# Attention, experts and gated layer on one core: another order of a pair's step on TensorE, ScalarE and VectorE

**Trace summary.** How to read it: one execution, slowest core, us unless ns; L and a number is a source line. 1 busy time by engine, 2 the same in 40 slices (tenths; PEclk the granted TensorE clock), 3 DMA queues, 4 the chain that set the end, 5 groups by cost and what they waited for, 6 DMA issues and landing times. The chain is left out here.

```text
span 1116.8 us, 21996 instructions
## 1 busy us (share of the span) xinstructions
PE 1092.9 (98%) x7296; PEld 966.4 (87%) x7297; DVE 765.9 (69%) x1410; ACT 602.0 (54%) x1445; POOL 361.3 (32%) x361
## 2 busy tenths in 40 slices
PE   8999999999899899999999999999999999999997
PEld 7666666666699899999999899999999999999997
DVE  7888888887876556565657875575579674673762
ACT  6878787878756455564656742341444443441440
POOL 6988999897521011101106012010002002000002
PEclk9999999999999999999999999999999999999999
DMA  5466756653377767777766431331331434331312
GB/s 129 114 182 181 190 149 174 156 151 91 81 191 193 201 168 189 194 196 191 196 186 175 121 115 52 111 107 55 102 106 40 115 103 148 114 99 55 108 37 99
DMA packets 241188, 149.66 MB, mean 134 GB/s; under 512 B 56606, under 2 KB 236958, under 8 KB 241126
## 3 DMA queue, kind: packets, MB, share of 16 engines
q1 hardware_dynamic: 236646, 133.80, 44.3%
q0 software_dynamic: 3568, 14.82, 4.4%
q10 hardware_dynamic: 912, 0.23, 0.1%
HBM read 128.29 MB, written 20.53 MB: 133 GB/s over the span
## 5 line engine op out<-in xcount | busy, mean ns | idle before, releaser
L2198 PE MATMUL qb<-BH,l_WH 128*128 128x448 f32 x504 | 185.6, 368 | 0.6 <-DVE quads L2007 0.6
L2200 PE MATMUL qb<-BH,l_WL 128*128 128x448 f32 x504 | 185.4, 368 | 0.0
L2199 PE MATMUL qb<-BL,l_WH 128*128 128x448 f32 x504 | 185.4, 368 | 0.0
L1903 ACT ACTIVATE l_WH<-stream 128x384 fp32r<-128x384 f32 x209 | 100.7, 515 | 127.7 <-PE ob L2221 102.4
L2139 POOL TENSOR_TENSOR quads<-quads 128x448 f32<-128x448 f32 x24 | 30.6, 1277 | 382.1 <-DVE quads L2007 382.1
L2007 DVE TENSOR_TENSOR quads<-qb,quads 128x448 f32<-128x448 f32 x168 | 100.1, 620 | 67.6 <-PE qb L2200 67.4
L2003 DVE TENSOR_TENSOR l_WL<-stream,l_WH 128x384 fp32r<-128x384 f32 x209 | 121.5, 599 | 20.4 <-ACT l_WH L1903 20.4
L877 ACT ACTIVATE PR<-sc,negmax 112x448 f32<-112x448 f32 x192 | 120.5, 640 | 17.8 <-DVE negmax L586 16.3
L1737 PE MATMUL yb<-HH,W2H 128*128 128x256 f32 (+1 forms) x384 | 112.9, 294 | 0.5 <-DVE W2L L1677 0.5
L2219 PE MATMUL ob<-l_WH,GH 128*128 128x384 f32 x336 | 112.5, 335 | 0.4 <-DVE Y L2087 0.2
L1738 PE MATMUL hb<-XL,W1H 128*128 128x256 f32 (+1 forms) x384 | 109.8, 286 | 2.9 <-issue 2.9
(11 more groups left out here) (282 smaller groups left out, 2508.3 us busy)
## 6 DMA issues: line engine op xcount, KB each, us to landing
raw<-in_moe_w_dram SPq DMA_DIRECT2D x68, 384.0 KB, 5.4
stream<-in_moe_w_dram SPq DMA_DIRECT2D x48, 512.0 KB, 4.7
stream<-w_sums SPq DMA_DIRECT2D x92, 192.0 KB, 2.4
w_sums<-Sb SPq DMA_DIRECT2D x12, 768.0 KB, 5.9
stream<-in_moe_w_out_dram SPq DMA_DIRECT2D x48, 192.0 KB, 2.4
stream<-in_moe_w_val_dram SPq DMA_DIRECT2D x36, 192.0 KB, 2.6
stream<-in_moe_w_gate_dram SPq DMA_DIRECT2D x33, 192.0 KB, 2.6
raw<-in_q_dram SPq DMA_DIRECT2D x24, 224.0 KB, 3.2
```

Of the source, the lines that this page charges most:

```text
L2198: nc.tensor.matmul(bank, wh, bh, start=(k == 0), stop=False)
L2199: nc.tensor.matmul(bank, wh, bl, start=False, stop=False)
L2200: mm = nc.tensor.matmul(bank, wl, bh, start=False, stop=(k == 2))
```

**Timings so far.**

- time, median of 3 runs: 1119.92 us (1119.68 to 1120.87)
- the profiled execution's own time, and its span: 1118.31 us, 1116.8 us
- mean granted TensorE clock: 0.998
- busy over the span: PE 98%, PEld 87%, DVE 69%, ACT 54%, POOL 32%
- busy in 180 to 240 us, in the steady part of attention: PE 60.00, DVE 51.87, ACT 46.75, POOL 54.46 us of 60
- one QL or KL in that part (DVE L654): 0.68 us
- PEld L1090 waits for ACT's copy (L891), 60 to 380 us: 2.4 us in 14 times
- POOL L473 waits for DVE's sums (L597), 60 to 380 us: 16.3 us in 9 times

**Computes.**

```python
def _attn_ref(q, k, v, g_q, g_k):          # 4 batches, 12 heads, 448 rows, 64 wide, fp32
    def rmsnorm(x, g):
        rms = np.sqrt(np.mean(x * x, axis=-1, keepdims=True) + 1e-06)
        return x / rms * g
    q_n, k_n = (rmsnorm(q, g_q), rmsnorm(k, g_k))
    scores = 1.0 / np.sqrt(64) * np.matmul(q_n, k_n.transpose(0, 1, 3, 2))
    scores = scores - np.max(scores, axis=-1, keepdims=True)
    attn = np.exp(scores)
    attn = attn / (np.sum(attn, axis=-1, keepdims=True) + 1e-09)
    return np.matmul(attn, v).astype(np.float32)

def reference(...):
    x = attention, heads side by side      # (1792, 768)
    x = _moe_ref(x=x, **moe_kwargs)        # 8 experts, one for each token
    return _moe2_ref(x=x, **moe2_kwargs)   # (sigmoid(x w_gate) * (x w_val)) w_out
```

**Change tried.** Three lists are put in another order; the operations, their sizes and their semaphores stay. On VectorE the sums of squares of pair n+2 go from the middle to the front of the step, the low part of Q goes ahead of the first two row maxima, and the reciprocal of the denominators and the pair's sum of squares move from the end to the middle. On ScalarE the high part of Q comes first, and some copies change places. On TensorE the step begins with Q's turn and a transposition of probabilities; K's turn comes right behind the first two score tiles, and the last two score tiles come behind the mix. The very first step has a list of its own.

```diff
--- before.py
+++ after.py
@@ -671,21 +671,21 @@
                 if isinstance(it, int) and n == 0:
                     first_maxima()
                     return
-                row_max(it, n, 0)
-                row_max(it, n, 1)
-                low(it, n + 1, 0, QL, QH, q_lo, q_hi)
-                b_copy(it, n - 1, 3)
                 if n > -1:
                     sums(it, n + 2, 0)
                     sums(it, n + 2, 1)
+                low(it, n + 1, 0, QL, QH, q_lo, q_hi)
+                row_max(it, n, 0)
+                row_max(it, n, 1)
+                over_den(it, n - 1)
+                pair_squares(it, n - 3)
+                b_copy(it, n - 1, 3)
                 low(it, n + 1, 1, KL, KH, k_lo, k_hi)
                 row_max(it, n, 2)
                 x_rows_out(it, n - 2)
                 row_max(it, n, 3)
                 logits(it, n - 2)
                 b_copy(it, n, 1)
-                over_den(it, n - 1)
-                pair_squares(it, n - 3)
 
             def emb_scale():
 
@@ -920,16 +920,16 @@
                 if isinstance(it, int) and n == 0:
                     first_exps()
                     return
+                high(it, n + 1, 0, QH, q_hi, q_turned)
+                b_copy(it, n - 1, 2)
                 a_copy(it, n - 1, 2)
-                b_copy(it, n - 1, 2)
-                high(it, n + 1, 0, QH, q_hi, q_turned)
                 exp(it, n, 0)
-                a_copy(it, n - 1, 3)
                 exp(it, n, 1)
                 high(it, n + 1, 1, KH, k_hi, k_turned)
+                a_copy(it, n - 1, 3)
                 out_T(it, n - 2)
+                b_copy(it, n, 0)
                 a_copy(it, n, 0)
-                b_copy(it, n, 0)
                 exp(it, n, 2)
                 a_copy(it, n, 1)
                 exp(it, n, 3)
@@ -1154,34 +1154,40 @@
                                                c.ident[0:E, 0:E])
                 last.then_inc(emb_turned, 1)
 
+            def opening():
+                keep_busy(tpb, 12)
+                scores(0, 0, 0)
+                scores(0, 0, 1)
+                keep_busy(tpb, 8)
+                turn(0, 1, 0)
+                turn_probs(0, 0, 0)
+                scores(0, 0, 2)
+                scores(0, 0, 3)
+                keep_busy(av, 7)
+                turn(0, 1, 1)
+                turn_probs(0, 0, 1)
+
             def step(it, n):
                 if isinstance(it, int) and n == 0:
-                    keep_busy(tpb, 12)
+                    opening()
+                    return
+                turn(it, n + 1, 0)
+                turn_probs(it, n - 1, 2)
                 scores(it, n, 0)
-                if isinstance(it, int) and n == 1:
-                    keep_busy(tqk, 7)
                 scores(it, n, 1)
-                if isinstance(it, int) and n == 0:
-                    keep_busy(tpb, 8)
-                turn_probs(it, n - 1, 2)
-                turn(it, n + 1, 0)
+                turn(it, n + 1, 1)
                 turn_probs(it, n - 1, 3)
                 mix(it, n - 2, 2)
                 mix(it, n - 2, 3)
-                opening = isinstance(it, int) and n == 0
-                if not opening:
-                    turn(it, n + 1, 1)
-                turn_probs(it, n, 0)
                 scores(it, n, 2)
                 scores(it, n, 3)
-                if opening:
-                    keep_busy(av, 7)
-                    turn(it, n + 1, 1)
+                turn_probs(it, n, 0)
                 turn_rows(it, n - 2)
                 route(it, n - 2)
                 turn_probs(it, n, 1)
                 mix(it, n - 1, 0)
                 mix(it, n - 1, 1)
+
             def count(OH, rest, tot, W, done):
 
                 oh = OH[:, :, :].rearrange("p e i -> p (e i)")
```

**Outcome.** Change in run time: +2.3%.

The changed kernel takes 1145.58 us (median of five runs, 1143.34 to 1148.45) against 1119.92 us before: 2.29% slower, ratio 1.0229 with a 95% interval of 1.0214 to 1.0245. The profiled execution took 1143.78 us, with a span of 1142.1 us and a mean granted clock of 0.995.

What follows compares the result with a forecast made beforehand. The prediction took TensorE to bound attention at 11.39 us a step, and a closed loop through VectorE's sums and the raw loads to raise this to about 12.6; 1119.9 + 23 gives 1143 us, 8 times in 10 between 1129 and 1152.

Steps and rivals of the forecast that it cites:

- TensorE's work stays, and a wait of 0.18 us in a step is all it could win: TensorE in attention: same operations; only the wait for ScalarE's copy can go, at most 4 us over 24 pairs.
- The closed round of 12.6 us: Attention step: VectorE's early sums wait for raw loads behind the mix they delay; period from 11.39 to about 12.6 us.
- 19 steps of plus 1.2 us, 23 in all: Attention steps whose raw loads stand behind a mix: some 19, each 1.2 us longer, so 23 us.
- The other steps give back under 1 us.: Steps outside the some 19 whose raw loads stand behind a mix: they win back under 1 us.
- That the place of the sums was the mistake: VectorE's step: sums moved ahead of Q's low part stall on raw loads; 4.6 us into the step this did not matter.
- GpSimd's share: Strongest opposite case: GpSimd and loads settle further ahead, only saved waits count, 1117 us; chance of faster 0.11.

**Why the prediction was right.**

The main cause of the 25.7 us: VectorE's sums of squares, now at the head of its step, wait for the squares of raw Q and K, whose load stands in SyncE's list behind V's load, which waits for the end of a mix; and in the new orders the sums hold back Q's low part, K's turn and that same mix. With the raw loads put ahead of V's and nothing else changed, the changed kernel took 1119.13 us in place of 1145.58, and its steady step 11.28 us in place of 12.68.

- **TensorE's work stays, and a wait of 0.18 us in a step is all it could win.** Right. TensorE has the same matmuls; freed of the late load its step is 11.28 us against 11.41 before, 2.4 us over 19 steps.
- **The closed round of 12.6 us.** Right. Forecast from lines of the profile before: 2.76 to K's load, 3.3 landing, 2.04 and 0.64 for squares and sum, 0.68 for Q's low part, 3.0 to the end of the mix, 0.2 for semaphores. Measured in the changed kernel: 2.75, 3.54, 2.67, 0.73 and 2.97, in sum 12.66. The mean step is 12.68. Mean step and forecast agree to 0.1 us, though single steps alternate between some 12.4 and 12.8. That the load is the link is shown by doses: raw loads ahead of one of V's four transfers, a step of 12.27 us; ahead of two, 12.07; ahead of all four, 11.28.
- **19 steps of plus 1.2 us, 23 in all.** Right: 19 steps of plus 1.27 us are 24.1.
- **"The other steps give back under 1 us."** This left out the start, and it is the term that was wrong. In step 1 TensorE waits 2.34 us for GpSimd's normalization at Q's turn, and the first transposition of mixed rows comes 2.6 us late; 1.4 us are given back behind the 19 steps, so the other steps cost 1.2 us. In a kernel with the raw loads early and step 1 by the old lists the wait, then 2.43 us, stood at the head of step 2, and the time did not change. What makes the 2.6 us is open: the sums alone at the head of the old orders made the start 2.4 us late as well. By the spans 24.1 + 2.6 - 1.4 = 25.3 us; the forecast had 23 less up to 1.
- **That the place of the sums was the mistake.** The prediction laid the whole price on the sums ahead of Q's low part, and that is only half the story. With the sums put back in the middle of the step and all else new, the kernel took 1171.85 us: Q's turn at the head of TensorE's step needs the sums that early, by way of GpSimd's power and normalization. The sums alone at the head of the old orders took 1133.5 us, 13.7 more than the kernel before. So Q's turn calls for early sums, early sums call for early raw loads, and the last link was missing.
- **GpSimd's share.** The prediction named GpSimd only on the side where it would help. It was some 90% busy in this stage before and could have been the cause. Some 2.5 us less of its work in every second step left the changed kernel at 1145.6 us. But it was near: 12.27 us of its own work stand between two squares in every second step, 0.4 us less than the round. With the load 1.2 us earlier it is the bound of those steps, and the same cut then brought 1131.2 us down to 1126.9. That GpSimd's own stretch stays below the round was not worked out beforehand, and so far the forecast had luck.

**What to carry to other kernels.**

When an operation is moved ahead in an in-order list, follow its inputs back to the transfer that brings them and ask what that transfer itself waits for; if the answer lies behind the moved operation, the round has a length that can be summed from the old trace, and it is the new step. Moves belong together in chains: one of them undone can be worse than all or none (1171.85 us against 1145.58 and 1119.92), so test a reorder by moving the last missing link, here a load in the queue's list, before undoing its parts. A load that does not need a wait should not stand in a list behind one that does: here that order was worth 26 us to the new orders and nothing to the old ones, where the time was 1120.5 us with it.

**What the runs showed of the hardware that I had not expected.**

- A transfer ahead of another on the same queue costs more than its issue. With the 224 KB store of x between V's load and raw Q's, the squares began 3.9 to 5.9 us after K's load was issued, in place of 3.3 to 3.6. The Trainium skill, in "DMA: Bandwidth & Descriptors", section "Queues, rings and completion order", says that each DMA engine takes a ring's descriptors in their order; by that rule the load queues behind the store's bytes. The trace agrees in direction: some 0.5 us more where nothing was issued right behind the load. Where other transfers were, up to 2.4 us more was seen, and no run shows what share of that the store has.
- A wait of some 3 us in a round that is on TensorE's way costs twice. After 3.08 us of waiting the granted clock was 0.50 (1.2 GHz) over the next 5 us of full work, and the way from K's turn to the mix took 5.5 us in place of 2.97. In the changed kernel, where TensorE waited 0.88 us in the round shown and at most 1.4 us in any, it was 1.00 over 60 to 270 us. The Trainium skill, in "TensorE: Matmul & The Clock Gate", section "HAM oscillation — how this bites in real kernels", describes a kernel whose waits for DMA let the clock fall and rise by turns. The trace agrees, with 0.50 in 198 to 203 us and 1.00 in 204 to 208, and shows that inside a closed round the slower stretch lengthens the next wait. An edit of 0.7 us, with the later landing of the load, thereby cost 54 us by the medians, and 3.3 us a step in the profiled execution, the slowest of the four.
- An engine with slack on average can still be a bound. GpSimd needed about 10.3 us a step, but with its squares tied to a load in every step, and these loads 1.2 us earlier than in the changed kernel, the step with four extra operations took 12.27 us, and the short one could not make up for it.
